# x blocks stored to DRAM and reloaded, ELU weight groups moved between engines, and a new DMA order in a fused attention and feed-forward kernel

**Profile.** How to read it: one execution, slowest core, us unless ns; L and a number is a source line. 1 busy time by engine, 2 the same in 40 slices (tenths; PEclk the granted TensorE clock), 3 DMA queues, 4 the chain that set the end, 5 groups by cost and what they waited for, 6 DMA issues and landing times.

```text
span 741.1 us, 10814 instructions
## 1 busy us (share of the span) xinstructions
PE 700.1 (94%) x3637; PEld 634.9 (86%) x3637; DVE 479.7 (65%) x795; ACT 448.2 (60%) x911; POOL 423.3 (57%) x377
## 2 busy tenths in 40 slices
PE   6789999999999899968999999879999999999998
PEld 5689999999998788858999977769999889999886
DVE  6858888998888856986575802745555754655510
ACT  4579999999999973223342334546666625566641
POOL 6468889888888895616755189412213562121361
PEclk9999999999999999998999999999999999999999
DMA  7746466464671011131414166964654735646241
GB/s 151 167 101 135 89 140 144 95 142 97 146 174 42 1 29 28 47 110 29 157 30 170 35 205 250 336 254 148 249 192 193 256 86 198 225 163 251 87 128 42
DMA packets 72670, 102.35 MB, mean 138 GB/s; under 512 B 30104, under 2 KB 53352, under 8 KB 72616
## 3 DMA queue, kind: packets, MB, share of 16 engines
q1 hardware_dynamic: 70760, 101.27, 45.3%
q10 hardware_dynamic: 1856, 0.40, 0.3%
HBM read 65.02 MB, written 17.83 MB: 112 GB/s over the span
## 4 chain that ended last, share of the span: by engine, by line
PE 74%; ACT 9%; DVE 5%; issue 4%; POOL 3%; DMA 3%; SPq 1%; ACTq 0%; DVEq 0%; POOLq 0%
PE banks L783 12%; PE banks L784 12%; PE banks L785 12%; PE banks L1883 6%; PE banks L1882 6%; PE banks L1881 6%; PE banks L693 4%; PE banks L695 3%; PE banks L694 3%; PE banks L678 3%; ACT probs L399 3%; PE banks L664 3%; PE banks L679 3%; ACT p_hi L400 2%; POOL p_lo L333 2%
## 5 line engine op out<-in xcount | busy, mean ns | idle before, releaser
L333 POOL TENSOR_TENSOR p_lo<-probs,p_hi 128x384 fp32r<-128x384 f32 x192 | 199.8, 1058 | 48.6 <-ACT p_hi L400 48.0
L1280 POOL TENSOR_TENSOR out_l<-out_raw,out_h 128x512 fp32r<-128x512 f32 x60 | 83.2, 1414 | 173.1 <-ACT out_h L1393 173.1
L535 DVE TENSOR_REDUCE half_max<-banks 128x1 f32<-128x384 f32 x192 | 99.6, 548 | 30.1 <-PE banks L664 28.8
L399 ACT ACTIVATE probs<-banks 128x384 f32<-128x384 f32 x192 | 95.1, 495 | 25.2 <-PE banks L679 17.8
L400 ACT ACTIVATE p_hi<-banks 128x384 fp32r<-128x384 f32 x192 | 94.9, 494 | 0.0
L783 PE MATMUL banks<-mix_hi,in_h 128*128 128x384 f32 x224 | 76.8, 343 | 6.2 <-DVE sums L1750 6.1
L785 PE MATMUL banks<-mix_hi,in_l 128*128 128x384 f32 x224 | 75.8, 338 | 0.0
L784 PE MATMUL banks<-mix_lo,in_h 128*128 128x384 f32 x224 | 75.7, 338 | 0.0
L693 PE MATMUL banks<-p_hi,v_hi 128*128 128x384 f32 x192 | 66.7, 347 | 4.0 <-ACT inv L354 3.7
L695 PE MATMUL banks<-p_hi,v_lo 128*64 128x384 f32 x192 | 65.1, 339 | 0.0
L694 PE MATMUL banks<-p_lo,v_hi 128*128 128x384 f32 x192 | 64.3, 335 | 0.0
(11 more groups left out here) (215 smaller groups left out, 1927.4 us busy)
## 6 DMA issues: line engine op xcount, KB each, us to landing
out_raw<-in_moe_w_out SPq DMA_DIRECT2D x60, 256.0 KB, 5.2
in_h<-kept_in SPq DMA_DIRECT2D x16, 896.0 KB, 4.6
in_l<-kept_in SPq DMA_DIRECT2D x16, 896.0 KB, 6.5
operands<-wh SPq DMA_DIRECT2D x36, 384.0 KB, 7.0
wl<-wh SPq DMA_DIRECT2D x9, 384.0 KB, 6.8
v_raw<-in_v SPq DMA_DIRECT2D x16, 192.0 KB, 2.4
stage<-in_moe_w SPq DMA_DIRECT2D x24, 128.0 KB, 2.3
out_dram<-out_sb SPq DMA_DIRECT2D x12, 256.0 KB, 2.1
```

The costliest lines, as they stand in the source:

```text
L333: pool.tensor_tensor(p_lo[:, at, :], probs[:, step % RING, :], p_hi[:, at, :].bitcast(FP32), ALU.subtract).then_inc(pl_done, 1)
L399: act.activation(probs[:, step % RING, :], scores, ACT.Exp, scale=SCALE)
L535: dve.tensor_reduce(half_max[:, m % 2, n // 2, n % 2:n % 2 + 1], bank[:, 0:HALF], AX.X, ALU.max).then_inc(mx_read, 1)
L1280: pool.tensor_tensor(out_l[r % TILES_W][:], out_raw[r % TILES_W][:], out_h[r % TILES_W][:].bitcast(FP32), ALU.subtract).then_inc(out_lo, 1)
```

**Old kernel.**

- time, median of 3 runs: 744.29 us (742.58 to 744.64)
- the profiled execution, own time: 742.96 us
- its span: 741.1 us, mean granted TensorE clock 0.985

**Task.**

```python
# attention: batch 2, heads 8, tokens 768, head size 64; hashed with 6 bits of proj
mask = q_bucket[:, :, :, None] == k_bucket[:, :, None, :]
scores = where(mask, q @ k.T / sqrt(64), -1e9); attn = exp(scores - max)
x = (attn / (attn.sum(-1) + 1e-9)) @ v            # then (1536 tokens, 512)
# first feed-forward, w1..w3 (512, 768), w_out (768, 512): "experts" and "projection"
h = maximum(maximum(x @ w1, x @ w2), x @ w3)
y = h @ w_out
# second feed-forward, w_in (512, 2048), w_out2 (2048, 512): the ELU layer
h = y @ w_in
g = where(h > 0, h, exp(minimum(h, 0)) - 1)
out = g @ w_out2
```

**Change tried.** Attention's SyncE queue now also stores each normalised half block of x to a DRAM tensor `kept_x` (16 stores of 192 KB; ScalarE waits for a store before it overwrites the block). The blocks for the mixes of x are loaded from there (8 loads of 384 KB), and `x_plain` is gone. Of the eight groups of ELU weights, four (0 to 3) are made during the sets, with sums and low parts on GpSimd, and four (4 to 7) during the projection, with both on VectorE. Their high and low parts are stored under semaphores of their own, the buffers of the groups change, and the SyncE, ScalarE and GpSimd lists are reordered; among this, the first two loads of w_out2 tiles no longer wait for the last groups to be stored, and `stage_high(1, 0)` and `x_high(0, 3)` stand behind `first_copy(0)`. The diff, cut to its core:

```diff
@@ -219,6 +219,11 @@
         v_v = v.rearrange("b h (p t) d -> (b h) p t d", p=P)
         SPREAD1, SPREAD2 = 3 * 16, 2 * 16
+        def keep_x(sp, unit):
+
+            sp.wait_ge(x_done, unit + 1)
+            sp.dma_start(kept_x[:, unit * HALF:(unit + 1) * HALF], x[:, unit % 4, :]).then_inc(x_kept, 16)
+
         def sync(sp):
             def load_qk(pair, par, index, heads=(0, 1)):
@@ -246,6 +251,8 @@
             load_qk(1, 1, 0)
             def emit(s):
+                if 0 <= s.off - 3 < HEADS - 2:
+                    keep_x(sp, s.count(1, -3))
                 if s.has_max:
                     head = s.count(1, 1)
@@ -349,6 +356,7 @@
                 rows, unit = slice(h % 2 * D, h % 2 * D + D), h // 2 * 2 % 4 + half
                 if h % 2 == 0 and half == 0:
                     wait(act, xl_done, s.count(1, -3))
+                    wait(act, x_kept, s.count(16, -3 * 16))
                 act.wait_ge(pv_ready, s.count(2, half - 1))
                 act.activation(x[rows, unit, :], pv_ps[0:D, 0:HALF], ACT.Copy).then_inc(o_read, 1)
                 act.activation(inv[rows, unit, :], pv_ps[D:P, 0:HALF], ACT.Copy).then_inc(o_read, 1)
...
@@ -829,12 +837,12 @@
 A11, S1, S2, A12, S3, S4, A22 = range(7)
 SETS = (M1 - CLASSIC) // 2 * EXPERTS * B
 BLOCKS_W = SETS // B
-G_EARLY = 3
+G_EARLY = 4
 MIX_AT = [2 * GROUPS + i for i in (5, 6, 7, 8, 10, 11)]
...
@@ -1109,11 +1119,35 @@
             eng.wait_ge(out_copied[0], 2 * k)
             eng.wait_ge(out_copied[1], k)
+        def block_sums(eng, a, b, done, count):
+
+            a11, s1, s2 = [a[:, i, :] for i in range(3)]
+            a12, a21, s4, a22 = [b[:, i, :] for i in range(4)]
+            eng.tensor_tensor(s1, a21, a22, ALU.add).then_inc(done, 1)
+            eng.wait_ge(done, count + 1)
+            eng.tensor_tensor(s2, s1, a11, ALU.subtract).then_inc(done, 1)
+            eng.tensor_tensor(a21, a11, a21, ALU.subtract).then_inc(done, 1)
+            eng.wait_ge(done, count + 2)
+            eng.tensor_tensor(s4, a12, s2, ALU.subtract).then_inc(done, 1)
+
+        def in_add(eng, g):
+
+            eng.wait_ge(raw_loaded[g], 64)
+            block_sums(eng, *in_raw[g], in_sum, 4 * g)
+
+        def in_low(eng, g):
+
+            h, la, lb = made[g]
+            eng.wait_ge(in_sum, 4 * (g + 1))
+            for i, (x, plain, a, b) in enumerate(((la, in_raw[g][0], 0, 3), (lb, in_raw[g][1], 3, 7))):
...
-            def keep(g):
-
-                sp.wait_ge(in_lo, 2 * (g + 1))
-                h, la, lb = made[g]
-                for i, x, a, b in ((0, h, 0, 14 * P), (1, la, 0, 6 * P), (1, lb, 6 * P, 14 * P)):
-                    sp.dma_start(kept[g, i, :, a:b], x.rearrange("p a n -> p (a n)").bitcast(FP32)
-                                 ).then_inc(in_kept[g], 16)
+            def load_x(b):
+
+                for name, kt, l in (("11", 0, 0), ("12", 0, 1), ("22", 1, 1), ("21", 1, 0)):
+                    sp.dma_start(temp[b, name], x_block(kept_x, b, kt, l)).then_inc(x_loaded[b, name], 16)
+
+            def keep_high(g):
+
+                sp.wait_ge(in_hi, 2 * (g + 1))
+                sp.dma_start(kept[g, 0, :, :], made[g][0].rearrange("p a n -> p (a n)").bitcast(FP32)
+                             ).then_inc(h_kept[g], 16)
+
+            def keep_low(g):
+
+                for i, a, b in ((1, 0, 6 * P), (2, 6 * P, 14 * P)):
+                    sp.wait_ge(in_lo, 2 * g + i)
+                    sp.dma_start(kept[g, 1, :, a:b], made[g][i].rearrange("p a n -> p (a n)").bitcast(FP32)
+                                 ).then_inc(l_kept[g], 16)
+
+            def kept_both(g):
+
+                sp.wait_ge(h_kept[g], 16)
+                sp.wait_ge(l_kept[g], 32)
             def load_stage(w):
...
                 if q < GROUPS:
-                    sp.wait_ge(in_kept[g], 48)
+                    kept_both(g)
                 if q == 0:
-                    sp.wait_ge(in_kept[6], 48)
+                    kept_both(6)
                 if q == 1:
-                    sp.wait_ge(in_kept[4], 48)
+                    kept_both(5)
                     sp.wait_ge(h_lo, 2 * SETS * 2 // 3)
                 if q >= 2:
                     sp.wait_ge(p4_ready, q - 1)
...
@@ -1183,41 +1232,50 @@
             sp.wait_ge(w_ready, CLASSIC)
             load_stage(0)
+            for unit in range(HEADS - 2, HEADS):
+                keep_x(sp, unit)
             sp.wait_ge(xl_done, HEADS)
+            sp.wait_ge(x_kept, 16 * HEADS)
+            load_x(0)
+            load_x(1)
             load_raw(0)
             load_stage(1)
-            keep(0)
             sp.wait_ge(f_ready, EXPERTS * UNITS)
+            load_stage(2)
+            keep_high(0)
+            keep_low(0)
             load_raw(1)
-            load_stage(2)
             load_stage(3)
-            keep(1)
+            keep_high(1)
+            keep_low(1)
             load_raw(2)
             load_stage(4)
+            keep_high(2)
+            keep_low(2)
+            load_raw(3)
             load_stage(5)
-            keep(2)
+            keep_high(3)
             load_project(0)
             load_project(1)
+            keep_low(3)
             load_project(2)
             load_project(3)
             sp.wait_ge(e_p4, SETS)
-            load_raw(3)
-            load_raw(4)
-            load_raw(5)
-            keep(3)
-            load_raw(6)
-            keep(4)
-            keep(5)
-            load_raw(7)
-            keep(6)
+            for g in range(G_EARLY, GROUPS):
+                load_raw(g)
+            for g in range(G_EARLY, GROUPS - 1):
+                keep_high(g)
+                keep_low(g)
             load_in(0)
+            keep_high(GROUPS - 1)
+            keep_low(GROUPS - 1)
             load_in(1)
-            keep(7)
             sp.wait_ge(y_ready, KD * CHUNKS)
-            for g in (5, 7):
-                sp.wait_ge(in_kept[g], 48)
-            for r in range(4):
-                load_out(r)
+            load_out(0)
+            load_out(1)
+            kept_both(GROUPS - 1)
+            load_out(2)
+            load_out(3)
             for p in range(B):
                 for g in range(GROUPS):
...
@@ -1287,37 +1325,20 @@
                                    ).then_inc(w_ready, 1)
             stage_add(0)
-            in_add(0)
             stage_low(0)
-            in_low(0)
             stage_add(1)
             stage_low(1)
-            in_add(1)
-            stage_add(2)
-            stage_low(2)
-            in_low(1)
-            stage_add(3)
-            stage_low(3)
-            in_add(2)
-            stage_add(4)
-            stage_low(4)
-            in_low(2)
-            stage_add(5)
-            stage_low(5)
-            project_low(0)
-            project_low(1)
-            in_add(3)
-            in_low(3)
-            in_add(4)
-            in_low(4)
-            project_low(2)
-            in_add(5)
-            in_low(5)
-            project_low(3)
-            in_add(6)
-            in_low(6)
-            in_add(7)
-            in_low(7)
+            for g in range(G_EARLY - 1):
+                in_add(pool, g)
+                in_low(pool, g)
+                stage_add(g + 2)
+                stage_low(g + 2)
+            in_add(pool, G_EARLY - 1)
+            stage_add(BLOCKS_W - 1)
+            stage_low(BLOCKS_W - 1)
+            in_low(pool, G_EARLY - 1)
+            for m in range(KD):
+                project_low(m)
             for r in range(B * STEPS_R):
                 out_low(r)
...
-                act.wait_ge(in_kept[0 if k < SETS // 2 else 2], 48)
+                if k < SETS // 2:
+                    act.wait_ge(l_kept[0], 32)
+                else:
+                    act.wait_ge(h_kept[G_EARLY - 1], 16)
+                    act.wait_ge(l_kept[G_EARLY - 1], 32)
                 act.wait_ge(h_max, 4 * nth(k) + n + 1)
                 act.activation(hh[:, m, cols], set_bank(k, bank), ACT.Copy).then_inc(h_hi, 1)
             def mix_high(p, k0, k1, before, i, j, copies):
+                act.wait_ge(h_kept[G_EARLY], 16)
+                act.wait_ge(l_kept[G_EARLY], 32)
                 act.wait_ge(y_done, copies)
                 src = [block(p, 0, 0, k0, k1), block(p, 0, 1, k0, k1), block(p, 1, 1, k0, k1), block(p, 1, 1, k0, k1),
                        block(p, 1, 0, k0, k1), block(p, 1, 0, k0, k1), block(p, 0, 1, k0, k1)]
@@ -1381,6 +1408,8 @@
             def in_high(g):
+                if 1 <= g < G_EARLY:
+                    act.wait_ge(h_kept[g - 1], 16)
                 h = made[g][0]
                 for i, (x, a, b) in enumerate(((in_raw[g][0], 0, 3), (in_raw[g][1], 3, 7))):
                     act.wait_ge(in_sum, 4 * g + (2, 4)[i])
...
@@ -1439,17 +1468,15 @@
                 if u == 2:
                     x_high(0, 4)
                     x_high(0, 5)
-                    in_high(0)
                 if u == 3:
                     x_high(0, 6)
                 if u == 4:
                     x_high(1, 4)
```

(89 more changed lines are left out.)

**Outcome.** The edit cost 2.0% of the run time.

The changed kernel takes 758.35 us (median of 6 runs, 755.18 to 761.1) against 743.82 us before: ratio 1.0195, 95% interval 1.0169 to 1.0222. It is slower by 14.5 us, where 14 us of gain were forecast. The profiled execution took 758.03 us, its span is 756.2 us and its mean granted TensorE clock 0.966.

The account below looks back on a forecast made before the run. TensorE was taken to set the time from the experts on, with three holes between stages; 8.5 + 3.5 + 6 - 4 = 14 us gained, 744.3 to 730 us, with 722 to 739 holding it 8 times in 10.

Parts of the forecast that it names:

- The 1 us: Attention and projection: 1 us charged for new stores in attention and VectorE's pace in the projection.
- The hole at the start of the sets: Ahead of set 0's second product: without rebuilding x, VectorE keeps up; 6.53 us hole and slow matmuls, 8.5 us taken back.
- The charge in the sets: Sets: GpSimd gets one group more, about 7 us each, and ScalarE waits for its sums; 3 us charged.
- the forecast's way to a slower time: Sets: group sums hold ScalarE, GpSimd falls behind, 5 us in each of four pairs; about 755 us, slower 0.05.
- The holes of the projection: Projection: 2.61 us stop behind late mixes goes with groups done on VectorE before them; 3.5 us with slow matmuls.
- The hole at the start of the ELU layer: ELU layer's start: 5.77 us hole from w_out2 loads waiting for last group stores; two loads freed, 6 us gained.

**Why the prediction was wrong.**

It put the time at 730 us, 14 us faster; it came out at 758.35 us, 14.5 us slower. The main cause of the outcome is the place of one wait in SyncE's list. Attention runs in slots of one head each, and in every second slot, a spreading slot, SyncE copies (spreads) the operands of the next two heads, their hash bits last, to where TensorE reads them. Each store of x waits for VectorE's division, and it was put at the head of a slot, ahead of the loads of v, q and k and of the spreads. In the kernel before, with that wait alone added and nothing stored, the time rose from 743.34 to 782.07 us, by 38.7 us, which is just what attention lost after the change (262.7 to 301.4 us). The changed kernel with the stores moved behind the spreads, and ScalarE's wait for them put on two semaphores to suit, takes 719.85 us, 3.2% under the kernel before; it is called the mended kernel here. The semaphores are not what mends it: with them, but the waits at the head of the five spreading slots, it takes 760.2 us.

- **The step that failed: "I charge 3 us in the sets and 1 us for new stores in attention and VectorE's pace in the projection."** The 1 us holds as a price for transfers: the stores alone, placed behind the spreads of the kernel before, cost nothing (743.99 against 743.34 us, ratio 1.0004). What was not priced is that a wait in an in-order list stops all behind it. Before, SyncE ran ahead: the loads of a spreading slot were out 8 us before the spreads were due. With the wait at the head they could only go once VectorE had ended the previous slot, when the spreads were due as well. In the mended kernel, with the stores moved behind those loads but ahead of the spreads, they cost 6 us; ahead of both, 40.4 us; and at the head of the slots that spread nothing, no time at all. So most of the cost comes from the loads that the wait pushes in front of the spreads, and not from the 1.2 us by which the wait itself ends late. How much of it is the time to issue them (3.5 us in one slot) and how much the 16 DMA engines that they then share with the spreads was not separated: a spread of the next heads' operands took 9.1 us from issue to landing (median, from 90 us to 262 us) instead of 7.0 us. The Trainium skill ("DMA: Bandwidth & Descriptors", "Anatomy of one DMA — SWDGE (gpsimd) path") says that DMA engines don't wait on semaphores, but the issuing sequencer does before it dispatches. It says so beside GpSimd's transfers; the trace of SyncE's agrees: in the longest wait at the store, 22.1 us up to 128.5 us, SyncE issued nothing and the 16 DMA engines were 0.12 busy, and in the 16.9 us behind it they were 0.95 busy.
- **How 5 us of lateness became 38.7 us.** In one spreading slot the first spread went 5.3 us after the data was ready instead of 0.1 us, and this comes back in each of the five: from the spreads of that slot to the next ones 38.2 us pass instead of 30.5 us. TensorE waited 27.7 us for the hash bits instead of 2.2 us, in six waits of up to 6.7 us; its idle time in attention grew by 23.5 us in all, from 17.5 to 41.0 us. The other part is the clock: the 1392 matmuls of this stage took 260.38 us of busy time instead of 245.22 us, with a granted clock of 0.92 instead of 0.99. The two differences, 23.5 and 15.2 us, are the 38.7 us. The slow stretches follow the waits: TensorE waited 5.33 us for the bits up to 109.65 us, its granted clock was 0.51 from 109.6 to 116 us, which is the lower level, 1.2 instead of 2.4 GHz, and 1.00 in the 5 us behind. No run kept the waits and took away the slow clock, so the 15.2 us are given to the waits by this order in time, and by the whole kernel's mean granted clock: over all executions it is 0.966 to 0.977 in the changed kernel and 0.964 to 0.969 with the wait in the spreading slots alone, but 0.986 to 0.998 in the mended kernel and the two that only move its stores elsewhere; and the wait alone takes the kernel before from 0.972 to 0.985 down to 0.954 to 0.961.
- **The hole at the start of the sets: right in its cause, and about right in size.** The forecast took back 8.5 us where VectorE rebuilt the blocks of x. The loads of x alone bring 7.5 us (736.35 us against 743.86 us) and leave 2.83 us of the hole of 6.53 us; taking them out of the mended kernel costs 6.6 us (726.45 against 719.85 us). With all of the change, units and sets are 11.3 us shorter. The last part goes, as the traces show it, because GpSimd no longer makes a group of weights beside VectorE's sums of blocks of x: two of those sums took 4.56 us beside it and 2.01 us without. No run tested that by itself.
- **The charge in the sets: wrong.** The forecast took 3 us because GpSimd gets two groups more there than it had, at about 7 us each, which was to fill its time. The price of a group is about right (its busy time rose by 15.2 us, from 50.07 to 65.25 us), but that is 65 of 88.2 us, and TensorE waits 0.5 us in the whole stage. The feared build-up of GpSimd's lateness, the forecast's way to a slower time, did not happen; the slower time came from attention, to which it had given no more than a share of 1 us.
- **The holes of the projection: right that they go, undersized, and only one of two causes.** 3.5 us were taken, 7.3 us came. The forecast counted one hole of 2.61 us, but TensorE stood 4.92 us in that stage before the change, in holes of 1.79, 0.52 and 2.61 us, and lost some 2.4 us more in slower matmuls. It named the mixes that VectorE made late beside GpSimd, and that is what stood ahead of the last hole: one of their subtractions took 2.74 us, where it takes 0.55 us after the change, while GpSimd worked 2.70 us on a low part. The Trainium skill ("GPSIMD Engine Reference", "Key points") has it that GpSimd shares its SBUF interfaces with VectorE and contends with VectorE's instructions that have two SBUF inputs; the trace fits that. The other two holes it missed: ScalarE stood up to 4.80 us waiting for GpSimd's group sums, with a finished tile's copy behind it, and TensorE waited for that copy. The cure for both is the move to VectorE: with the sums and low parts back on GpSimd the projection of the mended kernel is 56.3 us long again and the time 727.88 us, with ScalarE standing up to 5.20 us at those sums.
- **The hole at the start of the ELU layer: about the right size, wrong cause.** 6 us were taken and 5.1 us came, but the lifted wait of the first w_out2 loads did not bring them: with it restored the mended kernel takes 720.64 instead of 719.85 us. Lifted in the kernel before, it brings only 2.3 us against a hole of 5.77 us, because ScalarE gets the tiles only 7.1 us after their issue, with the DMA engines 0.97 busy. After the change the stores of the last group are issued 20 us before the end of the projection, where in the kernel before they were issued 6 us before it, so the wait no longer binds. That this earlier end is what closes the hole is read from the traces and was not tested alone. The likely reason for it is that four groups instead of five are made in the projection, and that their raw weights are loaded together instead of waiting for one another's buffers. The move to VectorE is not needed for that part: with the groups on GpSimd the ELU layer is as short (253.7 us).

The five stages account for the measured time: +38.7 - 2.1 - 9.2 - 7.3 - 5.1 = +15.0 us, against a difference of the spans of 15.1 us.

**What to carry to other kernels.**

Before adding a wait to an engine's list, ask how far that list runs ahead of its producers, and put the new instruction behind everything whose own condition is met earlier; price the place and not only the transfer. Here the stores of x cost nothing or some 39 us by where they stood. And read every stage that a diff touches, above all those where it seems to add only a little: three gains that came, 23.7 us in all, did not save a forecast that gave the fourth place a share of 1 us.

**What the runs showed of the hardware.**

- Fourteen stores of 192 KB to DRAM during attention left the time as it was (743.99 against 743.34 us), where the 16 DMA engines had been half busy (0.52) without them.
- A small transfer can be late because of what is issued just ahead of it: the bits of 36 KB, issued straight behind six spreads of 384 KB, let TensorE start only 5.1 us after the issue of the first two had ended (143.71 to 148.81 us). In the same slot of the kernel before they were issued 3.3 us behind the spreads, and TensorE did not wait; in that whole stage it waited for bits once, for 2.2 us.
- In the changed kernel TensorE's granted clock is 1.00 from the units to the end of the ELU layer, where it had been 0.96 in the sets and 0.97 in the projection. In the sets the hole of 6.53 us came with 2.7 us more of matmul time, 9.2 us together.
